# Projections of v moved into the first attention tiles, values as whole fp32 products of two experts in the column halves

## The edit

The projections run q, k of the first expert pair, then q, k of the second; the six of v come one by one, the first two around the first exponentials and the others in the first four tiles, in the banks of the values product. v and the probabilities are kept as whole fp32 values. The values product takes the two experts of a pair together: each is an fp32 matmul with 64 output rows, one in each column half of TensorE, into one PSUM bank; it starts four tiles behind instead of two and is cut in four parts. The transposed probabilities go out in one copy, by ScalarE from one bank and by VectorE from the other. The share transpose writes the second half of the values bank; the multiplication by it moves from GpSimd to VectorE, which reads the outputs in PSUM, and the steps half and join are gone. q's swap has a semaphore for each expert pair, ont has four buffers instead of three, and the weights' splits of GpSimd are placed anew.

```diff
-    GROUPS = ([(0, ep, tg) for ep in range(EP) for tg in range(NG)] + [(2, c, 0) for c in range(NC)]
-              + [(1, ep, tg) for ep in range(EP) for tg in range(NG)])
-    PROJ = len(GROUPS)
-    V_FROM, K_FROM = EP * NG, EP * NG + NC
...
+    QK_GROUPS = [(w, ep, tg) for ep in range(EP) for w in (0, 1) for tg in range(NG)]
+    V_FROM = len(QK_GROUPS)
+    PROJ = V_FROM + NC
+
+    def group_at(n, first):
+
+        qk_groups = QK_GROUPS
+        return qk_groups[n] if n < V_FROM else (2, n - V_FROM, 0)
...
+    def proj_bank(n, first):
+
+        return B_PROJ[n % 4] if n < V_FROM else (B_AV, B_ON)[n % 2]
...
     MIXTURE = []
-    for n in range(PROJ):
+    for n in range(V_FROM):
         MIXTURE.append(("project", n))
-        if n == PROJ - 2:
-            MIXTURE += [("scores", 0), ("scores", 1), ("exp", 0)]
-    MIXTURE += [("exp", 1)]
+        if n == V_FROM - 2:
+            MIXTURE.append(("scores", 0))
+    MIXTURE += [("scores", 1), ("exp", 0), ("project", V_FROM), ("exp", 1), ("project", V_FROM + 1)]
...
-        if n % 2 == 0 and n >= 4:
-            MIXTURE.append(("half", n // 2 - 2))
-        last = [("values", n - 2)] if n >= 2 else []
+        if n % 4 == 0 and n >= 8:
+            MIXTURE.append(("mult", n // 4 - 2))
+        last = [("values", n - 4)] if n >= 4 else [("project", V_FROM + 2 + n)]
         if n >= 4 * E - 2:
             MIXTURE += last
             last = []
         if n + 2 < TILES:
             MIXTURE.append(("exp", n + 2))
         MIXTURE += norm[1] + last
-        if n % 2 == 0 and n >= 4:
-            MIXTURE.append(("join", n // 2 - 2))
         if n % 4 == 3:
             if n >= 7:
-                MIXTURE.append(("share", n // 2 - 2))
+                MIXTURE.append(("share", n // 4 - 1))
             MIXTURE.append(("weights", n // 4))
...
-        order = [("up", 0), ("half", UNITS - 2), ("join", UNITS - 2), ("values", TILES - 2), ("up", 1), ("values", TILES - 1),
-                 ("half", UNITS - 1), ("join", UNITS - 1), ("up", 2), ("share", UNITS - 1)]
+        order = [("up", 0), ("mult", PAIRS - 2)] + [("values", m) for m in range(TILES - 4, TILES)]
+        order += [("up", 1), ("share", PAIRS - 1), ("up", 2), ("mult", PAIRS - 1)]
...
+
+        with nc.sbuf_tensor("probs_t", [P, 4, NC, MT], fp32) as probs_t:
+            pass
+        x_all = sb("x_all", [P, 4 * NC * MT], fp32r)
...
-            x1 = x1_wide[:, :, 0:DM]
-
-        vh = sb("vh", [P, NC, EP, 4, HD], fp32r)
-        v_high, v_low = vh[:, :, :, 0:4:3, :], vh[:, :, :, 1:3, :]
...
+        x1 = sb("x1", [P, NC, DM])
+        v_s = x1[:, :, 0:E * HD]
...
-        def outputs(u):
-
-            return bank((B_AV, B_ON)[u % 2], MT)
+        def probs(u):
+
+            return probs_t[:, 3, :, :] if u == 0 else probs_b if u == 1 else probs_t[:, (u - 2) % 4, :, :]
+
+        def outputs(q):
+
+            return psum[:, (B_AV, B_ON)[q % 2], 0:MT], psum[:, (B_AV, B_ON)[q % 2], MT:2 * MT]
...
-            split(0)
-            split(1)
-
-
-            later = {("gate", GATE_STEPS): (2,), ("weights", 0): (3,), ("weights", 1): (4,), ("weights", 2): (5,)}
+            for i in range(W_1):
+                split(i)
...
-                elif step == "share":
-                    q = n // 2
-                    pool.wait_ge(s["sum_done"], b * UNITS + n + 1)
-                    pool.wait_ge(s["share_out"], b * PAIRS + q + 1)
-                    if q >= OR:
-                        pool.wait_ge(s["wo_done"], b * NC + 2 * ((q - OR) // EP) + 2)
-                    g.tensor_tensor(ont[:, q % OR, HI, :], osum[:, q % 2, :], share[:, :], ALU.mult)\
-                        .then_inc(s["ont_hi"], 1)
-                    g.tensor_tensor(osum[:, q % 2, :], osum[:, q % 2, :], share[:, :], ALU.mult)\
-                        .then_inc(s["ont_mul"], 1)
+                elif step == "mult":
+                    q = n
+                    pool.wait_ge(s["ont_mul"], b * PAIRS + q + 1)
                     pool.wait_ge(s["ont_hi"], b * PAIRS + q + 1)
-                    pool.wait_ge(s["ont_mul"], b * PAIRS + q + 1)
                     g.tensor_tensor(ont[:, q % OR, LO, :], osum[:, q % 2, :], ont[:, q % OR, HI, :].bitcast(fp32),
                                     ALU.subtract).then_inc(s["ont_lo"], 1)
...
+                    w, x, tg = group_at(n, b == 0)
                     if w < 2:
                         for odd in range(2):
                             rows = slice(HD * odd, HD * odd + HD)
-                            ins = copy(qk[rows, w, 2 * x + odd, tg * GT:(tg + 1) * GT], psum[rows, B_PROJ[n % 4], 0:GT])
+                            ins = copy(qk[rows, w, 2 * x + odd, tg * GT:(tg + 1) * GT], psum[rows, proj_bank(n, b == 0), 0:GT])
                     else:
                         if n == V_FROM:
                             act.wait_ge(s["x1_free"], b + 1)
-                        ins = copy(v_high[:, x, :, :, :],
-                                   bank(B_PROJ[n % 4], E * HD).rearrange("p (k a d) -> p k a d", k=EP, a=2))
+                        ins = copy(v_s[:, x, :], bank(proj_bank(n, b == 0), E * HD))
                     ins.then_inc(s["proj_hi"], 1)
                 elif step == "gate" and n == GATE_EXP - 1:
                     act.wait_ge(s["gate_sub"], b + 1)
@@ -636,29 +648,21 @@
                     src = psum[:, B_SC[n % 2]:B_SC[n % 2] + 2, :].rearrange("p a c -> p (a c)")[:, 0:w]
                     a.activation(px[:, n % 2, 0:w], src, ACT.Exp, bias=nm[:, n:n + 1], scale=1.0,
...
                     src = psum[:, B_SC[n % 2]:B_SC[n % 2] + 2, :].rearrange("p a c -> p (a c)")[:, 0:w]
                     a.activation(px[:, n % 2, 0:w], src, ACT.Exp, bias=nm[:, n:n + 1], scale=1.0,
                                  accum_out=rs[:, n:n + 1]).then_inc(s["exp_done"], 1)
-                elif step == "turn":
+                elif step == "turn" and n % 2 == 0:
                     x = n
                     n, j0, nj = PTC[x]
                     u = n // 2
                     act.wait_ge(s["pt_done"], b * PTN + x + 1)
-                    if n % 2 == 0 and j0 == 0 and u >= 2:
-                        act.wait_ge(s["av_done"], b * UNITS + u - 1)
-                    copy(probs_t[:, u % 2, HI, j0:j0 + nj, (n % 2) * P:(n % 2 + 1) * P],
-                         quad(B_PT[x % 2])[:, 0:nj, :]).then_inc(s["pt_hi"], 1)
-                elif step == "half":
-
-                    u, q, even = n, n // 2, n % 2 == 0
-                    act.wait_ge(s["av_done"], b * UNITS + u + 1)
-                    if q >= 2:
-                        act.wait_ge(s["ont_lo"], b * PAIRS + q - 1)
-                    to, fr = (slice(0, HD), slice(HD, P)) if even else (slice(HD, P), slice(0, HD))
-                    copy(osum[to, q % 2, :], outputs(u)[fr, :]).then_inc(s["half_done"], 1)
+                    if u >= 4 and x == PT_FROM[u // 2]:
+                        act.wait_ge(s["av_done"], b * PAIRS + u // 2 - 1)
+                    copy(probs(u)[:, j0:j0 + nj, (n % 2) * P:(n % 2 + 1) * P],
+                         quad(B_PT[0])[:, 0:nj, :]).then_inc(s["pt_act"], 1)
                 elif step == "share":
-                    q = n // 2
+                    q = n
                     act.wait_ge(s["share_done"], b * PAIRS + q + 1)
                     if q > 0:
                         act.wait_ge(s["ont_mul"], b * PAIRS + q)
-                    copy(share[:, :], bank(B_ON, MT)).then_inc(s["share_out"], 1)
+                    copy(share[:, :], outputs(q)[1]).then_inc(s["share_out"], 1)
                 elif step == "wo":
                     w = n
                     act.wait_ge(s["wo_done"], b * NC + w + 1)
...
-                        low(v_low[:, x, :, :, :], v_high[:, x, :, :, :],
-                            bank(B_PROJ[n % 4], E * HD).rearrange("p (k a d) -> p k a d", k=EP, a=2))
-                        vec.tensor_copy(lg[:, x, :], psum[:, B_PROJ[n % 4], E * HD:VG]).then_inc(s["proj_lo"], 1)
+                        vec.tensor_copy(lg[:, x, :], psum[:, proj_bank(n, b == 0), E * HD:VG]).then_inc(s["proj_lo"], 1)
...
-                elif step == "turn":
+                elif step == "turn" and n % 2 == 1:
                     x = n
                     n, j0, nj = PTC[x]
                     u = n // 2
-                    dve.wait_ge(s["pt_hi"], b * PTN + x + 1)
-                    at = slice((n % 2) * P, (n % 2 + 1) * P)
-                    low(probs_t[:, u % 2, LO, j0:j0 + nj, at], probs_t[:, u % 2, HI, j0:j0 + nj, at],
-                        quad(B_PT[x % 2])[:, 0:nj, :]).then_inc(s["pt_lo"], 1)
+                    dve.wait_ge(s["pt_done"], b * PTN + x + 1)
+                    if u >= 4 and x == PT_FROM[u // 2] + 1:
+                        dve.wait_ge(s["av_done"], b * PAIRS + u // 2 - 1)
+                    vec.tensor_copy(probs(u)[:, j0:j0 + nj, (n % 2) * P:(n % 2 + 1) * P],
+                                    quad(B_PT[1])[:, 0:nj, :]).then_inc(s["pt_dve"], 1)
...
```

(135 more changed lines are left out.)

7 lines of the change are left out of this document (1 added, 6 removed).

## The computation

```python
def _moe_ref(x, w_gate, wq, wk, wv, wo):            # x: 4 x 768 x 384, E = 4, Hd = 64
    ...
    for e in range(E):
        q = x @ wq[e]
        k = x @ wk[e]
        v = x @ wv[e]
        scores = scale * (q @ k.transpose(0, 2, 1))
        scores = np.where(causal, -1000000000.0, scores)
        scores = scores - scores.max(-1, keepdims=True)
        a = np.exp(scores)
        a /= a.sum(-1, keepdims=True) + 1e-09
        ye = a @ v @ wo[e]
        for kk in range(K):
            mask = topk[:, :, kk] == e
            out += mask[..., None] * w[:, :, kk:kk + 1] * ye
```

## The kernel as it stood

| what | value |
|---|---|
| time, median of 3 runs | 781.68 us (779.97 to 783.45) |
| the profiled execution's own time | 778.73 us |
| its span | 777.1 us |
| mean granted TensorE clock | 0.987 |
| TensorE matmul busy | 718.4 us (92%), 6320 instructions |
| TensorE weight load busy | 666.5 us (86%) |
| VectorE busy | 473.5 us (61%) |
| ScalarE busy | 297.5 us (38%) |
| GpSimd busy | 167.7 us (22%) |
| HBM over the span | 38 GB/s |
| TensorE busy, 264 to 315 us (tiles of the second batch) | 43.70 of 51 us |
| VectorE / ScalarE busy, 264 to 315 us | 41.36 / 39.05 us |

### One profiled run, no edit

How to read it: one execution, slowest core, us unless ns; L and a number is a source line. 1 busy time by engine, 2 the same in 40 slices (tenths; PEclk the granted TensorE clock), 3 DMA queues, 4 the chain that set the end, 5 groups by cost and what they waited for, 6 DMA issues and landing times.

```text
span 777.1 us, 16194 instructions
## 1 busy us (share of the span) xinstructions
PE 718.4 (92%) x6320; PEld 666.5 (86%) x6320; DVE 473.5 (61%) x1181; ACT 297.5 (38%) x773; POOL 167.7 (22%) x240
## 2 busy tenths in 40 slices
PE   6669897999999898999999989899999998989998
PEld 5559787998999887899989978899989997879998
DVE  6866875367564687447575487635665568854322
ACT  1124785221112488421211368622211148842211
POOL 6965594100000014300000002411000000431000
PEclk9999999999999999999999999899999999989999
DMA  9995000032543200003635400000533030000000
GB/s 142 169 298 125 2 1 1 1 62 43 89 56 66 79 1 2 2 1 62 83 63 78 107 0 2 1 1 22 82 49 56 9 95 0 3 1 1 22 21 21
DMA packets 120138, 37.23 MB, mean 48 GB/s; under 512 B 114896, under 2 KB 115680, under 8 KB 120064
## 3 DMA queue, kind: packets, MB, share of 16 engines
q1 hardware_dynamic: 116320, 26.36, 21.8%
q0 software_dynamic: 3744, 9.85, 4.2%
HBM read 25.17 MB, written 4.72 MB: 38 GB/s over the span
## 4 chain that ended last, share of the span: by engine, by line
PE 70%; DVE 11%; issue 5%; ACT 5%; POOL 3%; POOLq 0%; ACTq 0%; DVEq 0%
PE psum L1110 20%; PE psum L1124 19%; PE psum L1012 6%; PE psum L1015 3%; PE psum L1049 3%; PE psum L1085 3%; PE psum L951 3%; DVE x_all L713 2%; PE psum L967 2%; PE psum L1065 2%; PE psum L931 2%; ACT x_all L592 2%; DVE qk L713 1%; DVE xn L865 1%; PE psum L1094 1%
## 5 line engine op out<-in xcount | busy, mean ns | idle before, releaser
L1110 PE MATMUL psum<-qk,w 128*128 128x256 f32 x1296 | 184.5, 286 | 0.0
L1124 PE MATMUL psum<-w,qk 128*128 128x384 f32 x864 | 179.2, 344 | 2.8 <-ACT share L592 2.3
L1110 PEld LDWEIGHTS psum<-qk,w 128*128 128x128 f32 x1296 | 168.2, 188 | 3.1 <-issue 1.2
L1124 PEld LDWEIGHTS psum<-w,qk 128*128 128x128 f32 x864 | 145.1, 188 | 7.3 <-DVE qk L878 3.1
L878 DVE SCALAR_TENSOR_TENSOR qk<-psum,qk 128x256 fp32r<-128x256 f32 x144 | 60.7, 422 | 146.4 <-ACT qk L677 146.0
L677 ACT ACTIVATE qk<-psum 128x256 fp32r<-128x256 f32 x144 | 55.2, 383 | 228.5 <-PE psum L1110 228.5
L713 DVE TENSOR_TENSOR x_all<-psum,x_all 128x512 fp32r<-128x512 f32 (+3 forms) x152 | 75.4, 510 | 29.2 <-ACT x_all L592 27.6
L592 ACT ACTIVATE x_all<-psum 128x512 fp32r<-128x512 f32 (+3 forms) x152 | 65.8, 455 | 42.7 <-PE psum L979 25.8
L713 DVE TENSOR_TENSOR qk<-psum,qk 64x384 fp32r<-64x384 f32 (+1 forms) x88 | 48.9, 556 | 38.3 <-ACT qk L592 37.3
L1065 PE MATMUL psum<-x_all,vh 128*128 128x256 f32 (+1 forms) x384 | 67.8, 300 | 3.9 <-ACT share L592 3.8
L637 ACT ACTIVATE px<-psum,nm 128x640 f32<-128x640 f32 (+2 forms) x96 | 61.0, 635 | 20.2 <-DVE nm L832 18.9
(11 more groups left out here) (123 smaller groups left out, 985.4 us busy)
## 6 DMA issues: line engine op xcount, KB each, us to landing
q_swap<-qk SPq DMA_DIRECT2D x32, 192.0 KB, 3.5
ld<-in_alpha_dram SPq DMA_DIRECT2D x24, 192.0 KB, 3.2
ld<-in_q_dram SPq DMA_DIRECT2D x24, 192.0 KB, 4.0
ld<-in_k_dram SPq DMA_DIRECT2D x24, 192.0 KB, 4.6
w_in<-in_moe_w_ch_dram POOLq DMA_DIRECT2D x6, 768.0 KB, 10.4
out_dram<-x_wide POOLq DMA_DIRECT2D x18, 192.0 KB, 2.3
ldv<-in_v_dram SPq DMA_DIRECT2D x24, 96.0 KB, 4.2
ldv<-in_v_dram SPq DMA_DIRECT2D x24, 64.0 KB, 3.6
```

The lines of the kernel that those rows point to most:

```text
L1110: ins = mm(bank(B_UP[m % 2], MT), w1[:, wa, kt, f * P:(f + 1) * P], xnt[:, xa, kt, c0:c0 + MT], start=kt == 0 and wa == xa == HI, stop=kt ...
L1124: ins = mm(bank(B_ACC[t], DM), hid(m)[:, ha, t * P:(t + 1) * P], w2[:, wa, f, :], start=f == 0 and ha == wa == HI, stop=f == FT - 1 and wa ...
```

## Expected

The prediction took TensorE as the bound, busy 718.4 of 777.1 us. From 781.7 us it took 8 for the values product and 16 for waits, added 2 given back: about 760, likeliest 758 us, range 744 to 774.

## On the chip

Faster: a run takes 2.7% less time than it did.

The changed kernel takes 760.31 us in the median (759.86 to 761.86, 4 runs) beside 781.5 us of the kernel before on the same chip: ratio 0.9731, 95% interval 0.9705 to 0.9757, or 21 us less. The profiled execution took 760.64 us, its span is 759.0 us, the granted clock 0.993. The profiled execution of the kernel before took 778.73 us, so the two profiles differ by 18.1 us, and 3 us of the 21 stand in no trace.

A forecast was written before the change was run, and what follows sets the result against it.

The forecast's parts named there:

- the waits as the larger term: TensorE's four waits in the attention stage, 21.1 us in sum: 16 us expected back, beside 8 us from the values product.
- 2 us to be given away: About 1 us at the first down product over four batches, and another at the start.
- the sum of 760: 781.7 - 8 - 16 + 2 = about 760 us; 758 likeliest, as a few smaller first-tile waits should shrink too.
- v's projections fill gaps of the first tiles: Mixture stage: v's projections fill gaps of the first tiles, one ground for the 16 us of waits expected back.
- The share has its own half bank: Share transpose: join gone and the share in its own half bank, one ground for the 16 us expected back.
- The product's term, 8 us saved,: Values product: fp32 matmuls in column halves cost 46 to 58 us, not 73; 8 us counted, part being overlapped pipeline fill.
- 138 at best: Values product: ns a record for 256 columns in halves, scaled from the kernel's existing fp32 column-part products; 171 at worst.
- the way to a slower kernel that it named: Values product: column halves don't overlap, product some 100 us, time about 800 us; slower had chance 0.08.
- The first down product was to give back about 1 us: First down product waits for the share product, which VectorE takes from GpSimd: about 1 us over the four batches.
- another 1 us was allowed: At the start, v's weights and a third piece of w1 are wanted sooner: about another 1 us given back.

## Looking back

### Why the time fell by 21 us, and where the prediction was right and wrong

**The main cause.** The kernel is faster because TensorE stopped waiting in the mixture stage. Its waits fell from 55.0 to 39.2 us in the profiled executions and its busy time stayed nearly the same (718.4 to 716.5 us). Two parts of the change are shown to matter, by putting them back. With q, v, k as the order of the projections again, all of them in front of the tiles, the kernel took 768.05 us, 8.6 us more than the changed one (uncertain by 3 us), while with v in front of the tiles but behind k the difference was within the noise. In the old order the transposes of the first tile wait 1.3 us a batch, and the first scores 0.65 us, for VectorE's low parts of the last k projections. With the transposed probabilities evicted twice again it took 768.99 us, 11.5 us more by the ratios (uncertain by 4 us) and 8.2 us between the profiled executions. A third, the step between values and share, is shown to lie on TensorE's path (a VectorE copy put there cost 33 us), but its worth in the kernel before, where that wait and the next summed to 11.5 us, was not measured by itself. The parts are not additive.

**The forecast of 758 us with the waits as the larger term** held: 16 us were to come back from four waits of 21.1 us (before the share transpose, twice before the transposes of the probabilities, before the values product), and 2 us to be given away. Those four fell to 1.4 us, so 19.7 us came back. The first scores' waits for k's evictions and for the exponential, 4.7 us, went as well, against 0.8 us for the DMA that swaps q. Rows of the kernel before, with that of the first down product:

```profile
PE psum L1032 <- DVE qk L713: 2.6, 4, 0.6
PE psum L1124 <- ACT share L592: 2.3, 4, 0.6
PE psum L1032 <- ACT px L637: 2.1, 4, 0.7
```

New or grown waits gave back 9.7 us: 4.4 at the first down product, 2.3 at wo, 1.7 at the norm's transposes, 1.3 at v's second projection. With 1.9 us less in the linear attention that nets to 15.8 us, where the forecast had 14. What came back and what was given away were both underestimated, and these errors cancelled. With the 1.9 us of TensorE's busy time the two profiles account for 17.7 us of their 18.1, where the forecast's terms came to 22. That the median fell by 21 us, to 760.31 us, so close to the sum of 760, is in part luck.

**"v's projections fill gaps of the first tiles"** was wrong. With all six behind k and in front of the tiles the kernel took 760.8 us at a ratio of 0.9772 (0.9728 to 0.9815), not to be told from 0.9731, and TensorE had no wait in the first tiles. It is the order that counts: a k projection ends in VectorE's two subtractions of 0.556 us each behind two ScalarE copies, and before, only the scores of one tile stood between the last of them and the first transposes. v's projections now end in one ScalarE copy and a 0.16 us copy of VectorE, and six of them cover k's evictions.

**"The share has its own half bank"** named the wrong part. Values and share still lie in one bank here, in its two halves. The wait went because nobody reads the outputs between the values product and the share transpose: the multiplication reads both afterwards. The half bank alone, in the kernel before, was not tried: ScalarE's read of one half could then meet TensorE's write of the other. The Trainium skill, PSUM — Partial Sum Buffer, section "PSUM bank collisions raise a hardware error", says that two engines on one bank and the same 32 partitions at the same time collide even at disjoint columns; no run here shows a collision.

**The product's term, 8 us saved,** is the step that failed: TensorE's busy time fell by 1.9 us. The forecast let two fp32 matmuls of 64 output rows run side by side in the column halves, and they do overlap, fully. The timeline of the changed kernel:

```profile
275.51 0.43 PE L1071 MATMUL psum<-probs_t,x 128*64 128x256 f32 x1
275.52 0.43 PE L1071 MATMUL psum<-probs_b,x 128*64 128x256 f32 x1
275.78 0.38 PE L1071 MATMUL psum<-probs_t,x 128*64 128x256 f32 x1
275.79 0.38 PE L1071 MATMUL psum<-probs_b,x 128*64 128x256 f32 x1
276.00 0.38 PE L1071 MATMUL psum<-probs_t,x 128*64 128x256 f32 x1
276.00 0.38 PE L1071 MATMUL psum<-probs_b,x 128*64 128x256 f32 x1
```

The two experts start within 10 ns of each other and the next pair 0.21 us later: 107 ns a record, where the forecast had 138 at best, scaled from the linear attention's records. That also rules out the way to a slower kernel that it named, two halves one after the other. What it left out is the price of going into this product and out of it. The weight load in front of it has idle time that nothing in the profile releases; first the values product's row of the changed kernel, then that of the kernel before:

```profile
  issue: 10.9, 64
```

```profile
  issue: 0.7, 4
```

That is 10.9 us in 64 pieces of 0.17 us, and the product is cut in 20 pieces a batch, 80 in all. (The old product had waits of another kind there, 7.0 us in 16 pieces for VectorE's low parts of the probabilities.) A pair of experts over six chunks takes 2.98 us and four gaps of 0.16 us, 3.62 us together, where two units of the old product took 2 x (0.79 + 0.74) = 3.06 us. With the product in two parts instead of four, TensorE was busy for 708.7 us instead of 716.5: 0.24 us for each of 32 switches saved. For 80 switches that is 19 us, an estimate from this run, which is why a product whose columns ran at full rate saved next to nothing: its forms went from 73.1 to 69.1 us, and TensorE's busy time as a whole by 1.9 us. That v's projections were cut up too isn't the reason: with them in front of the tiles TensorE was busy for 716.7 us.

The Trainium skill, TensorEngine Tiling (Array Packing), section "Key Properties", says that changing the tiling mode, and not merely the tile, drains TensorE. The gap of 0.17 us at 64 pieces agrees. No run here separates the mode from the fp32 weights in this product, but the linear attention of the kernel before has a case in which only the form changes. The operands are fp32 on both sides; TensorE's weight load goes on without a gap while the form stays 128*32, and is idle for 0.20 us where it becomes 64*32 (4.2 us in 20 such pieces over the span).

```profile
241.65 0.81 PEld L967 LDWEIGHTS psum<-fs,ldv 128*32 128x32 f32 x32 [0.26 <-issue]
242.44 0.24 PEld L973 LDWEIGHTS psum<-fs,state 128*32 128x32 f32 x8
242.88 0.37 PEld L979 LDWEIGHTS psum<-fs,state 64*32 64x32 f32 x16 [0.20 <-issue]
```

**A new wait was expected too small.** The first down product was to give back about 1 us over four batches; it waits 1.7 us in each, 6.7 us instead of 2.3. Its chain is ScalarE's copy of the share and two VectorE multiplications of 0.41 us, the first of which stood behind the low part of a block of the last network's hidden layer. **At the start** another 1 us was allowed; the first wo product of the first batch waits 4.4 us, where it waited 1.2, as GpSimd stands in the split of a piece of w2 (1.47 + 3.42 us) ahead of the low part of wo's operand.

**A wait is worth somewhat more than its row.** The double eviction put back added 6.3 us to the waits and 8.2 us to the profiled execution; the 11.5 us of the ratios can't be laid beside the waits of one execution. In one batch the mixture stage shortened by 5.0 us and the waits in it by 5.1 (8.5 to 3.4), although the product in it had become dearer by some switches. One reason is seen at a single wait of the kernel before: the first transposes of the second batch started 1.39 us after the last scores matmul, where 0.11 us is the step without a wait, so 1.28 us were lost and the row says 1.12; the row starts only when TensorE has run dry.

```profile
268.39 0.27 PE L1037 MATMUL psum<-future,ident_r 128*128 128x128 f32 x1
269.78 0.77 PE L1049 MATMUL psum<-ident,px 128*128 128x128 f32 x5 [1.12 <-DVE qk L713]
```

The other is the granted clock, which fell behind the sparse stretches that were looked at. With the values product in one piece, a stretch of 2.7 us in which TensorE was busy for 1.06 us, its longest wait 1.59 us, was followed by 3.8 us at 0.55, near the lower of the two levels, 1.2 GHz (the columns are the stretch, its length, busy us of TensorE, of its weight loads, VectorE, ScalarE and GpSimd, the granted clock, DMA share and GB/s):

```profile
284.80:287.50 2.70, 1.06 (x9) 0.65 (x7) 2.31 (x10) 1.70 (x5) 0.01 (x1) 1.00 0.01 3
287.50:291.30 3.80, 3.80 (x17) 2.71 (x19) 1.58 (x4) 2.25 (x6) 0.60 (x1) 0.55 0.00 0
```

The kernel before has such a stretch at the thin end of its first batch's tiles: 4.5 us at 0.62 from 122.5 us, behind 4.0 us in which TensorE was busy for 2.02. Over the span the mean clock rose from 0.987 to 0.993 with the change; 0.006 of 777 us is an estimate of 5 us of TensorE's time won that way, and it hides in the busy time, where it made up for a dearer product. It is the smaller part: one of the 20 other executions of the kernel before had 0.993 as well and took 775.84 us, still 15 us more than the changed kernel's profiled execution at that clock. In the double eviction's 8.2 us there is no difference of clock, as its profiled execution has 0.993 too.

### What to carry to other kernels

Look at what stands last before a stage that starts with a short dependency: put there the work whose eviction is cheapest, and the work with the long eviction earlier. Two engines in turn on one PSUM bank, with two banks alternating, should each take a bank of their own if one pass is enough. Where small products run in column parts, count the switches into and out of them as well as their columns, and find the number of pieces by trial: one piece was 15 us slower than four, two pieces probably 3 us faster (uncertain by as much).

### What the runs showed of the hardware that was not expected

- Two fp32 matmuls with 64 output rows each, in the two column halves, ran at 0.21 us for a pair of 256-column records, each matmul being two records. In 64-column records of the linear attention's update the same form took 43 ns a record by busy time, which does not scale down from it (27 ns would).
- Each passage from full-width products into this form and back cost TensorE about 0.24 us of busy time (7.8 us for 32 passages), and 0.17 us shows in the profile as an idle weight load with the releaser "issue".
- The granted clock fell behind waits that were short and close together: 1.06 us busy out of 2.7 us were followed by 3.8 us at 0.55, and in the changed kernel the one wait of 4.4 us for wo's operand by 3.8 us at 0.58.
